# Edge tokens zeroed in SBUF, keys and queries in separate buffers, weights scaled on VectorE, transposes of the norm and output reads moved

## The edit

The zero token at either end is no longer written to HBM by small transfers at step 4: VectorE sets one column of each of the two xc tiles to zero (no_token), and the loads of xc leave that column alone. Keys and queries get raw buffers and semaphores of their own. The gain of the norm is multiplied into the weights by one VectorE instruction in place of four on ScalarE, and the steps at which the first eight weight tiles are taken in move from 6, 9, ..., 27 to 13, 15, ..., 27. The first feed-forward unit moves from step 22 to 23, and the transposes of the norm one step later. The first transfers are reordered, TensorE and ScalarE wait for less of them, and an Exp is done on ScalarE while they run. There are four p buffers instead of three. The outputs of the second block are read one step earlier. The global tokens' rows go to HBM directly and are loaded back for the norm.

```diff
-KSLOTS, QSLOTS, VSLOTS, PSLOTS, HSLOTS = 6, 3, 7, 3, 3
-U0 = 22
+KSLOTS, QSLOTS, VSLOTS, PSLOTS, HSLOTS = 6, 3, 7, 4, 3
+U0 = 23
...
-    return 72 if t == GT else 16 * (t // QT + 1) + 4 + t % QT
+    return 75 if t == GT else 16 * (t // QT + 1) + 5 + t % QT
...
-W_STEP = [6 + 3 * j for j in range(8)] + [68 + 2 * j for j in range(8)] + [U0 + N1 + 4 + 2 * j for j in range(8)]
+W_STEP = [13 + 2 * j for j in range(8)] + [70 + 2 * j for j in range(8)] + [U0 + N1 + 4 + 2 * j for j in range(8)]
...
-    y_parts = nc.dram_tensor("y_parts", [BATCH, P, 2 * KT, S + 2], f32, kind="Internal").ap()
+    y_parts = nc.dram_tensor("y_parts", [BATCH, P, 2 * KT, S], f32, kind="Internal").ap()
...
-        x_g = sb(xs, "x_g", [P, DM])
...
-        kq_raw = [sb(a, f"kq_raw{r}", [P, KQW]) for r in range(2)]
+        k_raw = [sb(a, f"k_raw{r}", [P, KW]) for r in range(2)]
+        q_raw = [sb(a, f"q_raw{r}", [P, S]) for r in range(2)]
...
+        x_g = sb(x2, "x_g", [P, DM])
...
-            def load_head(m):
+            def load_k(m):
                 if m == 2:
                     sp.wait_ge(klo0_ok, 1)
+                if m > 2:
+                    sp.wait_ge(klo_ok, m - 2)
+                sp.dma_start(k_raw[m % 2][0:D, :], kqT[m, :, 0:KW]).then_inc(k_in[m % 2], 16)
+                sp.dma_start(k_raw[m % 2][D:P, :], kqT[m, :, 0:KW]).then_inc(k_in[m % 2], 16)
+
+            def load_q(m):
                 if m >= 2:
                     sp.wait_ge(qglo_ok, m - 1)
-                sp.dma_start(kq_raw[m % 2][0:D, :], kqT[m]).then_inc(kq_in[m % 2], 16)
-                sp.dma_start(kq_raw[m % 2][D:P, :], kqT[m]).then_inc(kq_in[m % 2], 16)
+                sp.dma_start(q_raw[m % 2][0:D, :], kqT[m, :, KW:KQW]).then_inc(q_in[m % 2], 16)
+                sp.dma_start(q_raw[m % 2][D:P, :], kqT[m, :, KW:KQW]).then_inc(q_in[m % 2], 16)
 
             def load_v(m):
...
-                return (4 if j < 2 else W_STEP[j - 2] + 1)
+                return 7 if j < 2 else W_STEP[j - 2] + 2
...
-                    sp.dma_start(x_g[SG * b:SG * (b + 1), (r * GH + h) * D:(r * GH + h + 1) * D],
+                    sp.dma_start(x_rows[GT, SG * b:SG * (b + 1), (r * GH + h) * D:(r * GH + h + 1) * D],
...
-            def store_xg():
+            def load_xg():
+                sp.wait_ge(pv_ok, len(V_SEQ))
                 for r in range(2):
                     sp.wait_ge(xg_out[r], 16 * GH * BATCH)
-                sp.dma_start(x_rows[GT], x_g[:, :]).then_inc(xgs_out, 16)
+                sp.dma_start(x_g[:, :], x_rows[GT]).then_inc(xg_in, 16)
 
...
-                    sp.wait_ge(pad_out, 16 * 2 * BATCH)
...
-                sp.dma_start(xc[cc % 2][:, :, :].bitcast(f32),
-                             y_parts[b][:, :, CN * c:CN * c + CW]).then_inc(xc_in[cc % 2], 16)
+                sp.dma_start(xc[c][:, :, 1 - c:CW - c].bitcast(f32),
+                             y_parts[b][:, :, (CN - 1) * c:(CN - 1) * c + CN + 1]).then_inc(xc_in[c], 16)
...
-            load_head(0)
+            load_q(0)
+            load_k(0)
+            for u in range(2):
+                sp.dma_start(mask_raw[u], maskp[:, u, :]).then_inc(mask_in, 16)
+            load_k(1)
+            load_q(1)
             sp.dma_start(identf[:, :], ident).then_inc(const_in, 16)
-            for u in range(2):
-                sp.dma_start(mask_raw[u], maskp[:, u, :]).then_inc(const_in, 16)
+            for m in range(3):
+                load_v(m)
             sp.dma_start(g_sb[:, :], gln).then_inc(const_in, 16)
             sp.dma_start(conv_sb[:, :, :], convw).then_inc(const_in, 16)
-            load_head(1)
-            for m in range(3):
-                load_v(m)
             for s in range(END):
                 for m in range(2, NHEADS):
+                    if max(2 * m - 7, 0) == s:
+                        load_k(m)
                     if max(2 * m - 6, 0) == s:
-                        load_head(m)
-                if s == 4:
-                    sp.wait_ge(const_ok, 1)
-                    zv = eg_sb[:, 2 * SG:P].rearrange("p (b k e) -> p b k e", b=BATCH, k=2 * KT)
-                    for b in range(BATCH):
-                        with nc.allow_non_contiguous_dma(reason="one zero token at each end"):
-                            sp.dma_start(y_parts[b][:, :, 0:1], zv[:, b, :, 0:1]).then_inc(pad_out, 16)
-                            sp.dma_start(y_parts[b][:, :, S + 1:S + 2], zv[:, b, :, 1:2]).then_inc(pad_out, 16)
+                        load_q(m)
                 for m in range(3, NHEADS):
                     if v_load_step(m) == s:
                         load_v(m)
...
-                if s == 70:
-                    store_xg()
+                if s == 68:
+                    load_xg()
...
-                    if s == (U0 + N1 + 3 if k == 0 else U0 + N1 + HALF * k + 6):
+                    if s == (U0 + N1 + 3 if k == 0 else U0 + N1 + HALF * k + 4):
                         load_yl(q)
...
-                    if s == C0 + FT2 * (cc + 1) + 3:
+                    if s == C0 + FT2 * (cc + 1) + 2:
...
+                    if cc < 2:
+                        pe.wait_ge(pad_ok, cc + 1)
...
-            pe.wait_ge(const_in, 80)
             pe.wait_ge(const_ok, 2)
             for s in range(END):
+                if s == 2:
+                    pe.wait_ge(const_in, 48)
...
+            def scale_up(j):
+                dve.wait_ge(const_in, 48)
+                dve.wait_ge(w_in[j % 2], 16 * (j // 2 + 1))
+                up_part = w_raw[j % 2][:, 0:DM].rearrange("p (k t) -> p k t", k=KT)
+                v.tensor_tensor(up_part, up_part, g_sb[:, :].unsqueeze(2).to_broadcast([P, KT, P]),
+                                ALU.mult).then_inc(wg_ok, 1)
+
+            def no_token(c):
+
+                if c == 0:
+                    dve.wait_ge(up_ok, N1 + HALF)
+                else:
+                    dve.wait_ge(up_ok, N1 + N2)
+                v.memset(xc[c][:, :, c * (CW - 1):c * (CW - 1) + 1].bitcast(f32), 0.0).then_inc(pad_ok, 1)
...
-                    if s == (ln_step(t) - 1 if t % QT > 1 else ln_step(QT * (t // QT))):
+                    if s == ln_step(t) - 1 - (t == GT) - (t % QT == 1):
...
-                if s == 71:
+                if s == 72:
                     ln_sums(BATCH)
+                if s in W_AT and W_AT[s] < 2 * HALF:
+                    scale_up(W_AT[s])
+                if s == U0 + N1 + HALF + 2:
+                    no_token(0)
+                if s == C0 + 1:
+                    no_token(1)
...
-                nc.scalar.copy(k_hi[m % KSLOTS][:, :], kq_raw[m % 2][:, 0:KW]).then_inc(khi_ok, 1)
+                nc.scalar.copy(k_hi[m % KSLOTS][:, :], k_raw[m % 2][:, :]).then_inc(khi_ok, 1)
...
-                    for k in range(KT):
-                        last = nc.scalar.mul(raw[:, P * k:P * (k + 1)], raw[:, P * k:P * (k + 1)], g_sb[:, k:k + 1])
-                    last.then_inc(wg_ok, 1)
                     act.wait_ge(wg_ok, j + 1)
                 at = j if j < 2 * HALF else j - 2 * HALF
                 nc.scalar.copy(w_hi[at][:, :], raw[:, :]).then_inc(whi_ok, 1)
...
+            act.wait_ge(const_ok, 1)
+            nc.scalar.activation(nbias[:, 0, 0:1], minus_half[:, 0:1], ACT.Exp).then_inc(warm_ok, 1)
             act.wait_ge(const_ok, 2)
-            act.wait_ge(const_in, 80)
-            for m in range(2):
-                k_high(m)
-                q_high(m)
+            q_high(0)
+            k_high(0)
+            k_high(1)
...
-                if s in W_AT:
-                    weights_hi(W_AT[s])
-                if s > C0 + 3 and (s - C0 - 3) % FT2 == 0:
-                    read_o((s - C0 - 3) // FT2 - 1)
+                if s - 1 in W_AT:
+                    weights_hi(W_AT[s - 1])
+                if s > C0 + 2 and (s - C0 - 2) % FT2 == 0:
+                    read_o((s - C0 - 2) // FT2 - 1)
...
```

More of the change, by code:

```diff
@@ L211, in attention_mlp @@
         xs.close()
-        X_BYTES = 49408
         x2 = ExitStack()
@@ L220, in attention_mlp @@
         xb = [None, sb(x2, "xb1", [P, 2 * KT, 512], f32r)]
-        sb(x2, "pad2", [P, (X_BYTES - 49152) // 4])
         for f in range(HALF):
@@ L232, in attention_mlp @@
         xc = [None, sb(x3, "xc1", [P, 2 * KT, CW], f32r)]
-        sb(x3, "pad4", [P, (16384 - 8768 + X_BYTES - 49152 + 65536) // 4])
+        sb(x3, "pad4", [P, (16384 - 8768 + 65536) // 4])
         xc[0] = sb(x3, "xc0", [P, 2 * KT, CW], f32r)
@@ L254, in g_ps @@
             return y_ps if G < 2 else s_ps
-        const_in, const_ok, mask_ok = sem("const_in"), sem("const_ok"), sem("mask_ok")
-        kq_in = [sem(f"kq_in{r}") for r in range(2)]
+        mask_in, const_in, const_ok, mask_ok = sem("mask_in"), sem("const_in"), sem("const_ok"), sem("mask_ok")
+        warm_ok = sem("warm_ok")
+        k_in = [sem(f"k_in{r}") for r in range(2)]
+        q_in = [sem(f"q_in{r}") for r in range(2)]
         v_in = [sem(f"v_in{r}") for r in range(VSLOTS)]
@@ L267, in attention_mlp @@
         xg_out = [sem(f"xg_out{r}") for r in range(2)]
```

(55 more changed lines are left out.)

## The program it belongs to

```python
def _attn_ref(q_l, k_l, v_l, q_g, k_g, v_g):        # (4, 8, 512 or 32, 64)
    ...
    s_g = scale * np.matmul(q_g, k_all.transpose(0, 1, 3, 2))
    out_g = np.matmul(sm(s_g), v_all)
    s_ll = scale * np.matmul(q_l, k_l.transpose(0, 1, 3, 2))
    mask = np.abs(pos[:, None] - pos[None, :]) <= window
    s_ll = np.where(mask, s_ll, -1000000000.0)
    s_lg = scale * np.matmul(q_l, k_g.transpose(0, 1, 3, 2))
    s_l = np.concatenate([s_lg, s_ll], axis=-1)
    a_l = sm(s_l)
    out_l = np.matmul(a_l, np.concatenate([v_g, v_l], axis=2))
    return np.concatenate([out_g, out_l], axis=2).astype(np.float32)

def _moe_ref(x, g_ln, w_ch1, w_ch2):                # x (4, 544, 512), w_ch1 (512, 2048)
    ...
    xn = (x - mu) / np.sqrt(var + 1e-06) * g_ln
    ch = np.maximum(xn @ w_ch1, 0.0) @ w_ch2
    return (x + ch).astype(np.float32)

def _moe2_ref(x, w_in, conv_w, w_out):              # w_in (512, 1024), w_out (1024, 512)
    h = np.maximum(x @ w_in, 0.0)
    ...
    hp = np.concatenate([np.zeros((B, pad, D_ff)), h, np.zeros((B, pad, D_ff))], axis=1)
    for k in range(K):
        conv_out += conv_w[k][None, None, :] * hp[:, k:k + S, :]
    gate = 1.0 / (1.0 + np.exp(-conv_out))
    return (h * gate @ w_out).astype(np.float32)
```

## Where the time went without the edit

| what | value |
|---|---|
| median of three runs | 849.16 us (848.84 to 849.77) |
| the profiled execution | 854.52 us, span 852.6 us |
| busy share of the span: PE, PEld, DVE, ACT, POOL | 89%, 82%, 48%, 42%, 33% |
| PE busy from 0 to 60 us, from 60 to 120 us | 25.1 us, 38.1 us |
| PE busy from 120 to 300 us | 167.9 of 180 us |
| PE busy from 300 to 600 us | 292.7 of 300 us |
| PE busy from 600 to 853 us | 234.2 of 253 us |
| granted clock, mean of the span; 38 to 60 us; 60 to 120 us | 0.97; 0.61; 0.83 |

### Profiler output for the unedited kernel

One profiled execution on the slowest core, in us unless ns is written; L12 is line 12 of the kernel. 1 busy time (PEld: TensorE's weight loads), 2 busy tenths in 40 slices (PEclk: granted clock), 3 DMA queues, 4 the chain that ended last, 5 costly groups with the idle time before them and its releaser, 6 DMA issues.

```text
span 852.6 us, 16634 instructions
## 1 busy us (share of the span) xinstructions
PE 758.1 (89%) x6496; PEld 696.0 (82%) x6496; DVE 408.0 (48%) x990; ACT 360.6 (42%) x917; POOL 282.1 (33%) x241
## 2 busy tenths in 40 slices
PE   2636679998999899989999999999998999999997
PEld 2536568987898788978899988888888999999997
DVE  2536675558555855442111312212227667666664
ACT  3567766755665564344412321111114333333333
POOL 3638664634353342023304232102022222222222
PEclk9968889999999999999999998999999999999999
DMA  7875567445543550135334599561365221211201
GB/s 191 88 161 157 141 184 200 139 137 147 155 116 93 160 154 16 47 117 168 104 104 156 107 117 212 157 164 62 92 160 99 80 80 53 81 58 49 80 9 45
DMA packets 95901, 98.89 MB, mean 116 GB/s; under 512 B 18128, under 2 KB 75600, under 8 KB 95824
## 3 DMA queue, kind: packets, MB, share of 16 engines
q1 hardware_dynamic: 95824, 97.85, 45.3%
HBM read 67.91 MB, written 29.66 MB: 114 GB/s over the span
## 4 chain that ended last, share of the span: by engine, by line
PE 72%; DVE 6%; ACT 6%; DMA 5%; issue 5%; POOL 3%; SPq 2%; ACTq 0%; POOLq 0%; DVEq 0%
PE u_ps L502 30%; PE y_ps L502 21%; PE s_ps L502 14%; PE t_ps L544 4%; PE o_ps L502 4%; DMA xr<-x_rows 2%; DMA kq_raw<-in_kqT 1%; DVE ln_n L809 1%; DMA w_raw<-in_wall 1%; POOL q_st L1075 1%; ACT w_raw L974 1%; DVE bst L794 1%; DVE v_res L715 1%; DMA y_parts<-yT 1%; DVE p_lo L739 1%
## 5 line engine op out<-in xcount | busy, mean ns | idle before, releaser
L816 DVE SCALAR_TENSOR_TENSOR hb<-u_ps,hb 128x384 fp32r<-128x384 f32 (+1 forms) x48 | 28.9, 602 | 178.3 <-ACT hb L988 178.3
L1104 POOL TENSOR_TENSOR hb<-gated,hb 128x272 fp32r<-128x272 f32 x64 | 55.0, 861 | 160.6 <-ACT hb L1016 160.6
L1089 POOL TENSOR_TENSOR w_lo<-w_raw,w_hi 128x1024 fp32r<-128x1024 f32 x24 | 57.1, 2381 | 130.5 <-ACT w_hi L978 130.5
L988 ACT ACTIVATE hb<-u_ps 128x384 fp32r<-128x384 f32 (+1 forms) x48 | 25.3, 527 | 176.4 <-PE u_ps L502 176.4
L502 PE MATMUL u_ps<-xc,w_hi 128*128 128x274 f32 x512 | 99.8, 289 | 0.0
L833 DVE SCALAR_TENSOR_TENSOR conv_h<-relu_h,conv_sb,conv_h 128x272 f32<-128x272 f32 x128 | 88.8, 694 | 4.5
L502 PE MATMUL u_ps<-xn,w_hi 128*128 128x256 f32 x448 | 86.7, 291 | 0.1
L1068 POOL TENSOR_TENSOR k_lo<-kq_raw,k_hi 128x736 fp32r<-128x736 f32 x31 | 56.4, 1820 | 76.4 <-ACT k_hi L898 75.2
L502 PEld LDWEIGHTS u_ps<-xc,w_hi 128*128 128x128 f32 x512 | 80.8, 189 | 0.2
L1002 ACT ACTIVATE relu_h<-u_ps 128x274 f32<-128x274 f32 x64 | 25.6, 400 | 129.2 <-PE u_ps L502 129.1
L502 PE MATMUL o_ps<-v_raw,p_hi 128*128 128x65 bf16 (+1 forms) x384 | 47.4, 201 | 31.0 <-DVE p_lo L739 25.0
(11 more groups left out here) (133 smaller groups left out, 2149.9 us busy)
## 6 DMA issues: line engine op xcount, KB each, us to landing
kq_raw<-in_kqT SPq DMA_DIRECT2D x64, 320.0 KB, 4.7
w_raw<-in_wall SPq DMA_DIRECT2D x24, 512.0 KB, 4.1
xc<-y_parts SPq DMA_DIRECT2D x8, 1096.0 KB, 5.9
v_raw<-in_vx SPq DMA_DIRECT2D x32, 260.0 KB, 5.0
y_parts<-yT SPq DMA_DIRECT2D x16, 512.0 KB, 6.6
xn_parts<-xn SPq DMA_DIRECT2D x14, 512.0 KB, 5.6
xb<-xn_parts SPq DMA_DIRECT2D x14, 512.0 KB, 6.9
y_first<-y_sb SPq DMA_DIRECT2D x17, 256.0 KB, 4.6
```

What stands on the lines that cost most here:

```text
L816: v.scalar_tensor_tensor(out=lo, in0=u_ps[n % 2][:, 0:width], scalar=0.0, in1=hi.bitcast(f32), op0=ALU.max, op1=ALU.subtract).then_inc(hlo ...
L1089: g.tensor_tensor(w_lo[at][:, :], w_raw[j % 2][:, :], w_hi[at][:, :].bitcast(f32), ALU.subtract).then_inc(wlo_ok, 1)
L1104: g.tensor_tensor(hb[sc % HSLOTS][:, 1, 0:CN], gated[sc % 2][:, :], hb[sc % HSLOTS][:, 0, 0:CN].bitcast(f32), ALU.subtract).then_inc(clo_o ...
```

## On the chip

Faster: a run takes 6.3% less time than it did.

The changed kernel takes 796.0 us (median of 4 runs, 794.28 to 798.33) against 849.46 us before: ratio 0.9371, 95% interval 0.9344 to 0.9398, 53.5 us less. The profiled execution before, at 854.52 us, was 5 us above its own median; the two profiles are 60.1 us apart (852.6 and 792.5 us), and which stage of the one before holds those 5 us no trace here can tell.

A forecast was written before the change was run, and what follows sets the result against it. It took TensorE, 89% busy, as the bound: its own work plus holes, mostly ahead of 117 us. Savings of 15 + 2.5 + 4 - 2 + 9 + 2 = 30.5 us gave 819 us, range 808 to 830.

The forecast's parts named there:

- the waits of the norm's transposes and the fourth p buffer: TensorE's waits for the norm's transposes, shorter, and a fourth p buffer: 2 us saved together.
- the weights: Ahead of the first feed-forward unit, ScalarE loses 1.3 us scaling each of about five weight tiles: 6 us, 4 counted.
- the output reads: Last stage: TensorE waits 10.4 us in seven pieces for the output read; reading a step earlier saves 9 us.
- the stall: TensorE's largest hole, 15.7 us ahead of the first unit, from single zero-token stores at step 4: 15 us saved.
- adverse case: Stall moves to VectorE waiting for weight transfers, later units lack weights, other gains lost: 855 us; little weight, slower 0.02.
- the later first unit: First feed-forward unit starts one step later, about 4 us, of which 2 are useful TensorE work: 2 us lost.
- The start: At kernel start, ScalarE waits for the last constant, then 1.28 us; reordered loads and early Exp save 2.5 us.

## Afterwards

### Why the prediction failed

The measured gain was 53.5 us (849.46 to 796.0), the forecast sum 30.5. The main cause is not one part but five together, which are worth more than the forecast gave them: the small stores taken out (with new rows of y_parts), the weights scaled on VectorE over later steps, the first unit and the norm's transposes moved, the output reads a step earlier, and keys and queries in tiles of their own. Put into the kernel before with nothing else of the change, these five take it to 0.9338 of its time, which is all of the change's 0.9371 within the intervals.

In what follows the front is the time up to the first up product of the first feed-forward block; the xn and xb stages are the up products of that block that read the tiles xn and xb, and the xc stage those of the second block. Between the profiles before and after, 60.1 us apart, the front is 24.8 us shorter (forecast 19.5), the xn stage 16.2 (forecast 2), the xb stage 5.9 (forecast nothing) and the xc stage 13.1 (forecast 9). So the step that failed most is one of the forecast's smallest terms: 2 us for the waits of the norm's transposes and the fourth p buffer, which was all that it had for the xn stage. Besides this it undervalued the weights and the output reads, left out two parts, and overvalued the stall. The mechanisms that it named were there. Of its adverse case (855 us, the stall moved to VectorE and later units without their weights) the runs show little: one wait of 2.7 us for a weight tile's low part with the weights moved alone, and 0.4 us of VectorE for a weight transfer in the changed kernel.

- **The stall behind the small stores, forecast 15 us, measured 9 to 10.** Without these stores (and with the new rows of y_parts) the kernel before takes 837.3 us instead of 849.0, and its front is 9.6 us shorter; put back into the changed kernel they cost 9.0 us. The cause was right: single elements moved at 2 to 9 GB/s and everything behind them waited. The step that failed was to take the whole 15.7 us wait of TensorE for the price: the transfers queued behind the stores have their own landing time, and without the stores ScalarE still waited 2.8 us for keys and 2.4 us for the weight tile. What can be saved is the delay less what the same engine waits for without it (0.8 and 14.3 us before, less 2.8 and 2.4, is 9.9).
- **The weights, forecast 4 us, measured 11 in the front.** The forecast counted 1.3 us of scaling for about five tiles and marked the 6 us down to 4. The trace has six tiles scaled ahead of the first unit (24 instructions, 7.7 us). With this part alone ScalarE's busy time in the front fell from 68.1 to 60.7 us, and what the forecast had not given to this part, the stall shrank as well, from 15.1 to 8.9 us: the front was 11.2 us shorter. Yet the kernel took 849.15 us, as before; by the profile later stages lost 5.0 us again. In company with the others the front kept its gain (101.0 us measured, 100.1 by the sum of single parts).
- **The norm's waits, forecast 2 us together with the fourth p buffer, and the later first unit, forecast a loss of 2 us.** With the first unit a step later and the norm's transposes moved, and nothing else, the kernel takes 844.5 us instead of 849.0. The later unit did as forecast: it comes 4.0 us later, and 2.1 us of TensorE's work come back in the xn stage, so the loss is about 2 us. The term that was mis-sized is the norm's: four short waits of the transposes for VectorE's rows, 6.7 us in all, are gone from that stage, which is 9.5 us shorter. With the stores, the weights and the output reads changed too it is 14.2 us shorter; which of them brings the other 4.7 us is open.
- **The output reads, forecast 9 us, measured 11.** The wait of 10.4 us in seven pieces is gone in every kernel with this part, and the xc stage is 10.9 us shorter with it. It was run only in company with other parts.
- **Keys and queries in tiles of their own, not priced at all, measured 6.** Added to four other parts it brings 805.85 down to 799.7 us. One tile could be loaded again only when its last reader, the low part of the queries on GpSimd, was done; with two, the keys' half is free as soon as the keys are split, and ScalarE's 5.8 us of waits for keys vanish. That these waits are the whole way to the gain is not shown: TensorE idled in the front as long as before (24.4 and 23.7 us from 12.5 us on), and its busy time fell from 64.8 to 57.1 us for the same products, at a granted clock of 0.87 instead of 0.79.
- **The rows of y_parts, not seen, measured 5.7 us of the xb stage.** The diff took away two columns, and with them rows of 2184 bytes whose data began 4 bytes in. With stores of 512-byte runs into them the transfers of y_parts landed in 6.0 us in the median and up to 16.8, against 4.2 and 7.2 with rows of 2176 bytes. The queue that carries them also carries the next inputs, so TensorE stood still for 3.4 us and was granted a lower clock for some of the stage, which made its products 2.3 us longer. The Trainium skill (DMA: Bandwidth & Descriptors, Specifications) gives 512 B as the least transfer for full rate, below which an engine reads, modifies and writes. The 4-byte stores at 2 to 9 GB/s agree. The 512-byte runs reach that size and still differ by layout here; whether by the length of the row or by where its data begin was not taken apart.
- **The start, forecast 2.5 us.** The kernel before sees its first keys copied at 9.87 us, the changed one at 6.02. Of this, by the first up product, 1.9 us are left between the kernel with five parts and the changed one (94.0 and 92.1 us). TensorE idles 5.8 us less up to there (31.1 and 36.9 us) but is busy 3.9 us longer, at a lower clock (0.82 and 0.87). The ratios of the two kernels, 0.9371 and 0.9338, can't be told apart, so what the start, the fourth p buffer, the global rows and the earlier loads of the residual's rows add is open.

The single parts do not add up to the five by medians. Three parts alone gave 11.7, 0 and 4.5 us, and the output reads 10.9 by their stage: 27 us. The four together took 805.85 us, which is 43 us below the 849.0 us of the kernel before on one chip and 50 us below its 856.1 us on the chip where they ran. By stages the front adds up within 1 us; of the rest, 4.7 us are in the xn stage, and the 5 us that the weights alone lost in later stages do not appear in company. What is left is not settled: the two medians of the kernel before differ by 7 us, and no trace shows it on the second chip.

### What to carry to other kernels

Price a diff stage by stage and hunk by hunk, small ones and shapes of tensors in HBM too: a part without a price counts as zero in the sum, and here such parts were worth 12 us. Add up short waits by stage before calling them small. When a transfer is late because of what is ahead of it in the queue, take for the gain the delay less the wait that the same engine has without it. Where work moves by one step, look also at which waits it removes in the next stage. And before a gain is put down to a wait that vanished, compare idle and busy time of the engine that sets the pace: here one gain of 7 us in the front was busy time at a higher clock.

### What the runs showed of the hardware

- Eight stores of 1024 single elements each (32 KB in all) moved at 2 to 9 GB/s for 8 us, and the transfers issued behind them on the same queue landed late: 9 us of a kernel of 800.
- Runs of 512 bytes into rows of 2184 bytes whose data begin 4 bytes in took the DMA engines 0.66 of the xb stage, with its other transfers, against 0.47 in rows of 2176 bytes whose data begin at the first byte; the largest landing time was 16.8 against 7.2 us.
- While TensorE waited much, ahead of the first unit, it was granted less than full clock in both kernels (0.82 on average up to the first unit in each), that is part of the time the lower of 1.2 and 2.4 GHz; from then on nearly always the full one. The kernel before waited out its stall with 0.3 us of work in the 15 us from 38 to 53 us, and was granted 0.61 then and in the 7 us behind. The changed kernel as a whole is not faster ahead of the first unit by clock, but the step from four parts to five is: 0.79 to 0.87, and 7.7 us less busy time for the same products.
- Short idle times were followed by a lower clock too: in the xb stage of the kernel before TensorE idled 2.1 us between 505 and 515 us, and was granted 0.74 from 510 to 515 us and 0.57 from 515 to 520 us, in which it was busy throughout.
